# Three reorderings in the start-up of a linear-attention kernel with two feed-forward layers: Pool's products, the first weight splits, and the first half's own products

## What was changed

Three things are done. Pool's products for the next half wait until VectorE has written the near entries of this half into A at both KT steps. For half 0 the product r'k goes from Pool to VectorE, inside sum_after at L4, and Pool's rk and u products go from L2 and L3 to L4 and L5; the sum of own products goes to L6, and the join to the first KT. Of the six early splits of weight pieces, which stood one each at L5, L6 and KT, four now stand at the second KT, one at the second S and one at half 1's second Tw. The load of half 1 also waits for the new VectorE product.

```diff
--- before.py
+++ after.py
@@ -153,17 +153,20 @@
     assert done == len(USES) and len(set(PROGRAM)) == len(PROGRAM) == len(USES) + NS + sum(len(x) for x in THIRDS + LATE)
 
     N1 = 3 * F1
-    EARLY = [("a", 0, name, b) for name in ("L5", "L6", "KT") for b in range(U)]
-    AHEAD = len(EARLY)
-
-    def splits(step):
-
-        return step in EARLY or (step[:2] == ("d", 0) and step[-1] == 2)
-
-
-    SPLIT1 = {step: x for x, step in enumerate([step for step in PROGRAM if splits(step)][:N1])}
+
+    EARLY = {("a", 0, "KT", 1): 4, ("a", 0, "S", 1): 1, ("a", 1, "Tw", 1): 1}
+    AHEAD = sum(EARLY.values())
+
+    SPLIT1 = {}
+    for step in PROGRAM:
+        n = EARLY.get(step, int(step[:2] == ("d", 0) and step[-1] == 2))
+        at = sum(len(x) for x in SPLIT1.values())
+        if n and at < N1:
+            SPLIT1[step] = range(at, min(at + n, N1))
+    assert sum(len(x) for x in SPLIT1.values()) == N1
+
+
     SPLIT2 = {("d", NS - 1, "v", j + 1, 2): j for j in range(F1 - 2)}
-    assert len(SPLIT1) == N1
 
     DOWNS = F2 - 1 + B
     STEPS2 = []
@@ -254,7 +257,7 @@
 
         d_r, d_mask, d_s = (sem(n) for n in ("d_r", "d_mask", "d_s"))
         d_w, d_dots, d_near, d_diag = sem("d_w"), sem("d_dots"), sem("d_near"), sem("d_diag")
-        d_zero, d_shift = sem("d_zero"), sem("d_shift")
+        d_zero, d_shift, d_after = sem("d_zero"), sem("d_shift"), sem("d_after")
         d_h, d_lo, d_xlo, d_wlo, d_elu, d_out = (sem(n) for n in ("d_h", "d_lo", "d_xlo", "d_wlo", "d_elu", "d_out"))
 
         def wait(eng, s, value):
@@ -329,6 +332,8 @@
                 if q > 0:
                     sp.wait_ge(s_att, count("a", q - 1, "Tk", 1))
                     sp.wait_ge(p_diag, 2 * q - 1)
+                if q == 1:
+                    sp.wait_ge(d_after, 1)
                 for x, src in ((2, w), (0, r), (1, k)):
                     for b in range(U):
                         dst = nat[:, x, b * PR:(b + 1) * PR, :].rearrange("p g (e d) -> p (g e) d", e=2)[:, :, 0:D]
@@ -503,7 +508,7 @@
                     last.then_inc(p_diag, 1)
 
 
-            FIRST_TERMS = {("L1", 1): "r'k", ("L2", 1): "rk", ("L3", 1): "u"}
+            FIRST_TERMS = {("L4", 1): "rk", ("L5", 1): "u"}
 
             def next_level_k(q, li, b):
                 L = 2 ** li
@@ -532,6 +537,8 @@
                                          ALU.mult).then_inc(p_sw, 1)
                         pool.wait_ge(p_sw, 2 * q + e + 1)
                     if q + 1 < NQ:
+
+                        pool.wait_ge(d_diag, 2 * (q + 1))
                         for part in ("r'k", "rk", "u"):
                             term(q + 1, part)
                 if q == 0 and (name, b) in FIRST_TERMS:
@@ -848,8 +855,8 @@
                     split_y(step[1])
                 else:
                     layer1(*step[1:])
-                if step in SPLIT1:
-                    split_w1(SPLIT1[step])
+                for x in SPLIT1.get(step, ()):
+                    split_w1(x)
                 if step in SPLIT2:
                     split_w2(SPLIT2[step])
                 if step == ("d", NS - 1, "v", F1 - 1, 2):
@@ -884,12 +891,30 @@
                 last.then_inc(d_r, 1)
 
             def sum_after(q):
-                dve.wait_ge(p_shift, q + 1)
+                if q == 0:
+                    dve.wait_ge(nat_loaded[1], 32)
+                    dve.wait_ge(shift_loaded, 32)
+                    after = shift[:].rearrange("p g e d -> p (g e) d")
+                    tt(after, after, nat[:, 1].rearrange("p g (e d) -> p (g e) d", e=2)[:, :, 0:D], ALU.mult).then_inc(d_after, 1)
+                    dve.wait_ge(d_after, 1)
+                else:
+                    dve.wait_ge(p_shift, q)
                 nc.vector.reduce_sum(dots[:, :, 2], shift[:].rearrange("p g e d -> p (g e) d"), axis=AX.X).then_inc(d_dots, 1)
 
             def sum_own(q):
                 dve.wait_ge(p_diag, 2 * (q + 1))
                 nc.vector.reduce_sum(dots[:, :, 1], prod[:].rearrange("p g e d -> p (g e) d"), axis=AX.X).then_inc(d_shift, 1)
+
+            def near_entries(q):
+
+                if q == 0:
+                    dve.wait_ge(d_zero, 7)
+                dve.wait_ge(d_dots, q + 1)
+                dve.wait_ge(d_shift, q + 1)
+                nc.vector.tensor_scalar(near[:], dots[:, :, 1:3], even, None, ALU.mult).then_inc(d_near, 1)
+                dve.wait_ge(d_near, 2 * q + 1)
+                nc.vector.scalar_tensor_tensor(near[:], dots[:, :, 0:2], odd, near[:], ALU.mult, ALU.add
+                                               ).then_inc(d_near, 1)
 
             def attention(q, name, b):
                 hf = q % HALF
@@ -924,17 +949,11 @@
                                 masks[own, li, half].bitcast(I32).rearrange("p (i l) -> p i l", l=L).unsqueeze(1)
                                 .to_broadcast([C, 2 * G, C // (2 * L), L]),
                                 bank[own, 0:G * C].rearrange("p (x i l) -> p x i l", x=2 * G, l=L)).then_inc(d_mask, 1)
-                    if name == "L5" and b == 0:
-
-                        if q == 0:
-                            dve.wait_ge(d_zero, 7)
-                        dve.wait_ge(d_dots, q + 1)
-                        dve.wait_ge(d_shift, q + 1)
-                        nc.vector.tensor_scalar(near[:], dots[:, :, 1:3], even, None, ALU.mult).then_inc(d_near, 1)
-                        dve.wait_ge(d_near, 2 * q + 1)
-                        nc.vector.scalar_tensor_tensor(near[:], dots[:, :, 0:2], odd, near[:], ALU.mult, ALU.add
-                                                       ).then_inc(d_near, 1)
+                    if name == "L5" and b == 0 and q > 0:
+                        near_entries(q)
                 elif name == "KT":
+                    if q == 0 and b == 0:
+                        near_entries(q)
                     dve.wait_ge(a_score, (NL - NM) * (q + 1))
                     dve.wait_ge(d_near, 2 * (q + 1))
                     i = P // 2
@@ -956,7 +975,7 @@
                     tt(decay(li + 1), two[:, :, :, 0], two[:, :, :, 1], ALU.mult).then_inc(d_w, 1)
                 if (q, name, b) == (0, "L4", 0):
                     sum_after(q)
-                elif (q, name, b) == (0, "L4", 1) or (q > 0 and (name, b) == ("Tw", 1)):
+                elif (q, name, b) == (0, "L6", 1) or (q > 0 and (name, b) == ("Tw", 1)):
                     sum_own(q)
                 elif (name, b) == ("S", 1) and q + 1 < NQ:
                     sum_after(q + 1)
```

## What the kernel has to compute

```python
def _attn_ref(r, k, v, w, u):                       # batch 4, heads 8, seq 768, head_dim 48
    ...
    for t in range(S):
        kt, vt, rt, wt = (k[:, :, t], v[:, :, t], r[:, :, t], w[:, :, t])
        cur = np.einsum('bhd,bhe->bhde', u[None] * kt, vt)
        y[:, :, t] = np.einsum('bhd,bhde->bhe', rt, state + cur)
        state = wt[:, :, :, None] * state + np.einsum('bhd,bhe->bhde', kt, vt)

def _moe_ref(x, w_gate, w_val, w_out):               # 3072 tokens, 384 -> 1536 -> 384
    gate = 1.0 / (1.0 + np.exp(-(x @ w_gate)))
    val = x @ w_val
    return (gate * val @ w_out).astype(np.float32)

def _moe2_ref(x, w_in, w_out):                       # 3072 tokens, 384 -> 2048 -> 384
    h = x @ w_in
    alpha = 1.0
    g = np.where(h > 0.0, h, alpha * (np.exp(np.minimum(h, 0.0)) - 1.0))
    return (g @ w_out).astype(np.float32)

def reference(**kwargs):
    ...
    attn_out = _attn_ref(**attn_kwargs)
    x = np.ascontiguousarray(attn_out.transpose(0, 2, 1, 3)).reshape(B * S, H * D)
    x = _moe_ref(x=x, **moe_kwargs)
    return _moe2_ref(x=x, **moe2_kwargs)
```

## The kernel as it stood

| what | value |
|---|---|
| time, median of 3 | 1128.24 us |
| the profiled execution's own time | 1124.52 us |
| its span in the trace | 1122.8 us |
| mean granted TensorE clock | 0.977 |
| busy: TensorE, VectorE, ScalarE, Pool | 95%, 59%, 43%, 24% |
| chain that ended last | TensorE 85%, VectorE 8%, ScalarE 2%, SyncE's queue 1%, DMA 1% |
| 53.5 to 110 us | TensorE busy 42.0 of 56.5 us, VectorE 42.3 |
| 110 to 250 us | TensorE busy 123.8 of 140 us, VectorE 107.5 |
| 250 to 700 us | TensorE busy 449.4 of 450 us |

### Its profile

How to read it: one execution, slowest core, us unless ns; L and a number is a source line. 1 busy time by engine, 2 the same in 40 slices (tenths; PEclk the granted TensorE clock), 3 DMA queues, 4 the chain that set the end, 5 groups by cost and what they waited for, 6 DMA issues and landing times.

```text
span 1122.8 us, 19998 instructions
## 1 busy us (share of the span) xinstructions
PE 1062.5 (95%) x8124; PEld 921.1 (82%) x8124; DVE 663.4 (59%) x914; ACT 482.6 (43%) x895; POOL 268.2 (24%) x258
## 2 busy tenths in 40 slices
PE   4677789999999999999999999999999999999998
PEld 4576778878787888888787888799899999999998
DVE  6878687787948785876678433353434333343433
ACT  2535433534343344334343333464445454454543
POOL 8424162444615351624253100000000000000000
PEclk7699999999999999999999999999999999999999
DMA  7573504041213404050500051120101010010000
GB/s 142 81 134 86 96 2 68 20 65 31 39 46 51 67 2 81 17 68 5 92 5 1 5 155 57 46 82 1 57 2 57 1 43 14 1 57 1 29 1 29
DMA packets 146651, 51.44 MB, mean 46 GB/s; under 512 B 116352, under 2 KB 144256, under 8 KB 146560
## 3 DMA queue, kind: packets, MB, share of 16 engines
q1 hardware_dynamic: 146560, 50.16, 22.4%
HBM read 39.52 MB, written 9.44 MB: 44 GB/s over the span
## 4 chain that ended last, share of the span: by engine, by line
PE 85%; DVE 8%; issue 2%; ACT 2%; SPq 1%; DMA 1%; POOL 0%; DVEq 0%; POOLq 0%; ACTq 0%
PE ps L657 26%; PE ps L690 18%; PE ps L682 17%; PE ps L666 11%; PE ps L597 5%; PE ps L582 3%; PE ps L617 2%; PE ps L623 2%; DVE RKW L879 1%; DVE A L941 1%; DVE A L922 1%; DVE RKW L883 1%; DVE WS L993 1%; PE ps L603 1%; PE ps L631 1%
## 5 line engine op out<-in xcount | busy, mean ns | idle before, releaser
L657 PE MATMUL ps<-xh,WS 128*128 128x512 f32 (+1 forms) x1008 | 255.0, 372 | 19.5 <-DVE xl L968 8.0
L711 ACT ACTIVATE hh<-work 128x512 fp32r<-128x512 f32 (+1 forms) x180 | 108.6, 603 | 297.0 <-DVE work L983 215.0
L657 PEld LDWEIGHTS ps<-xh,WS 128*128 128x128 f32 x1008 | 173.1, 192 | 48.7 <-DVE WS L993 7.7
L690 PE MATMUL ps<-WS,hh 128*128 128x384 f32 x768 | 195.6, 336 | 0.6 <-DVE hl L972 0.6
L972 DVE TENSOR_TENSOR hl<-work,hh 128x512 fp32r<-128x512 f32 (+1 forms) x180 | 130.8, 727 | 96.7 <-ACT hh L711 96.2
L666 PE MATMUL ps<-hh,WS 128*128 128x512 f32 (+1 forms) x504 | 160.7, 373 | 7.1 <-DVE hl L972 7.0
L513 POOL TENSOR_TENSOR RKW<-RKW,WL 128x256 f32<-128x256 f32 x144 | 124.2, 881 | 165.7 <-PE ps L597 141.0
L1010 DVE SCALAR_TENSOR_TENSOR work<-work,ps 128x512 f32<-128x512 f32 x96 | 66.0, 687 | 165.4 <-ACT work L827 165.4
L682 PE MATMUL ps<-xh,WS 128*128 128x512 f32 x576 | 161.5, 392 | 0.0
L690 PEld LDWEIGHTS ps<-WS,hh 128*128 128x128 f32 x768 | 139.8, 188 | 8.1 <-DVE hl L972 1.1
L657 PE MATMUL ps<-xl,WS 128*128 128x512 f32 (+1 forms) x504 | 133.0, 373 | 0.0
(11 more groups left out here) (70 smaller groups left out, 1280.6 us busy)
## 6 DMA issues: line engine op xcount, KB each, us to landing
nat<-in_w_dram SPq DMA_DIRECT2D x24, 192.0 KB, 3.6
nat<-in_r_dram SPq DMA_DIRECT2D x24, 192.0 KB, 4.9
nat<-in_k_dram SPq DMA_DIRECT2D x24, 192.0 KB, 5.3
V<-in_v_dram SPq DMA_DIRECT2D x24, 192.0 KB, 4.9
x_scratch<-work SPq DMA_DIRECT2D x12, 384.0 KB, 3.3
nat<-x_scratch SPq DMA_DIRECT2D x6, 768.0 KB, 6.0
out_dram<-A SPq DMA_DIRECT2D x5, 768.0 KB, 4.3
RKW<-in_moe_w_in_dram SPq DMA_DIRECT2D x16, 192.0 KB, 2.4
```

Source lines behind the costliest of these rows:

```text
L657: last = mm(ps[:, VAL if val else GATE, t], gate_w(a, val, j, c), xp[b][:, c, t], start=(i == 0 and c == 0), stop=(i == 2 and c == KC - 1))
L690: last = mm(ps[:, ACC2 + b, 0:HD], hp[ap][:, j % 2, b * P:(b + 1) * P], down2_w(wp, j), start=(j == 0 and i == 0), stop=(j == F2 - 1 and i ...
L711: return nc.scalar.activation(o, i, ACT.Copy)
```

## On the chip

Run time went down by 0.8%.

The change makes the kernel faster: 1115.69 us against 1125.75 us, medians of ten runs each on the same chips, a ratio of 0.992 (95% interval 0.9896 to 0.9944). Six of the ten runs of the kernel after took 1113.00 to 1115.82 us and four took 1120.26 to 1122.06, which is why the interval is wide. What parts the two groups is open: the mean granted clock was 0.978 to 0.992 in the six and 0.976 to 0.992 in the four. The profile is of the first group. The profiled execution took 1114.64 us, with a span of 1112.9 us against 1122.8.

What follows compares the result with a forecast made beforehand. VectorE's queue was taken to bound the first 54 us, with TensorE full behind 250 us. Savings of 2.9 + 2.2 + 2 - 1, about 6 us, less 3 given back, left 3: 1125.1 us, range 1121.3 to 1128.5.

Steps and rivals of the forecast that it cites:

- In later halves the delayed products just slow other VectorE work: about nothing.: Halves after the start: Pool's products, made later by the wait, would only slow other VectorE work, for about no gain.
- VectorE's queue sets the pace in half 0, and about 6 us come off it up to the second Y.: Half 0, first 54 us: VectorE's queue bounds, and splits, copies and r'k together save about 6 us.
- the four splits there: VectorE's queue ahead of half 0's first KT: removing four splits of 0.55 to 0.97 us saves about 2.9 us.
- The 2.2 us for the split between the two copies: Half 0, between the two copies into A: removing one split of 2.16 us saves about 2.2 us.
- The copies' saving: Half 0's two copies into A: with Pool waiting, 2 us saved on the two.
- The term for the product r'k on VectorE: Half 0: VectorE gains the r'k product of 768 elements, costing some 1.0 us.
- I give back 3 us, which leaves 3 us: Start, up to the dense matmuls: later splits, weight loads and later Pool products return 3 of the 6 us.
- The two splits among half 1's transposes: Ahead of the dense matmuls: two moved splits still have to be done among half 1's transposes, some 1 us.
- The other reason given, weight loads ahead of the move of y: SyncE: weight loads wait for splits, take about 5 us to issue; the move can start only some 3 us earlier.
- Behind 250 us TensorE is full and the change adds nothing.: Behind 250 us: TensorE is full and gains nothing more, so the start's gain reaches the end nearly whole.
- The way to the slower side: Pool's rk and u on half 0's path, plus late half 1 products, eat 6 us and one more: 1129.3 us; slower 0.10.

## Review

### Why the prediction missed: the right direction, a third of the size, and the wrong place

**The main cause.** The gain comes from Pool's products for the next half no longer running beside VectorE instructions that TensorE waits for, in halves 1 to 3, between 54 and 208 us: the last level in half 1, the near copies in halves 2 and 3. With Pool's wait as the only edit the kernel took 1114.84 us, a ratio of 0.9897 to the kernel before, and with the wait at halves 1 to 3 alone 1116.09 us (0.991). The full change has 0.992, whose interval overlaps that of the wait alone; the full change without the wait has 0.9992, no difference. That it is contention and not order was shown by a kernel with no wait whose products covered one or two heads of 16: ratio 0.9886. TensorE's waits for Pool itself hardly changed from 54 to some 210 us (4.1 us before, 3.9 after).

Part of the gain is TensorE's clock. Behind 6.10 us of idle time in half 1 the granted clock of the kernel before was 0.50 (1.2 GHz) from 109.3 to 115.0 us; the kernel after, with 1.57 us of idle time there, had 1.00 (2.4 GHz) from 105.1 to 112.0 us. Three matmuls that took 0.52 us at 1.00 took 0.84 us at 0.50. Of the other kernels, the two that kept an idle time of 6.1 us had 0.50 and 0.57 behind it, and the three with 1.57 to 1.71 us had 1.00.

**"In later halves the delayed products just slow other VectorE work: about nothing."** This step failed, and it holds the whole gain. The prediction went from the first 54 us straight to the full TensorE behind 250 us, though in the kernel before TensorE was busy only 124.5 of the 154 us from 54 to 208. It took for granted that a microsecond of Pool's work costs VectorE the same wherever it lies. It doesn't. In half 1 of the kernel before, four multiplications of the last level took 6.25 us beside the products, a weight split stood behind them in VectorE's queue, and TensorE was idle for 6.10 us until that split was done; with the change they took 1.73 us and TensorE's idle time was 1.57 us. Behind the near copies the same products meet the update of the state, which reads the matmul's result and took 0.55 us a piece beside them as without them, and the sum (0.95 us both times); a low part still grows from 0.42 to 1.07 us there. From VectorE's split of the first layer's first input set to that of the third (the first and third dense set) the kernel before needed 165.04 us, the kernel after 154.62, so 10.4 us were gained, 7.2 of them by the state update of half 1 (119.98 - 52.35 = 67.6 us behind the first dense set before, 113.60 - 53.13 = 60.5 us after). Of these 7.2 us, 4.5 are the shorter idle time and 2.2 lie behind it: the same work took 10.6 us from the end of the idle time to the state update before (109.39 to 119.98) and 8.4 after (105.16 to 113.60), more than half of it at the lower clock in the first case. In halves 2 and 3 TensorE's waits for the near copies fell from 4.4 to 1.5 us.

The place matters more than the wait as such. With the products let go as soon as the last level was done, that level took 1.73 us too, but the products then fell on the splits, a low part (2.06 us) and the first near copy (2.08 us) of half 1. TensorE stood idle 1.58 and 2.42 us, its granted clock fell to 0.50 all the same (111.0 to 115.0 us), and the near copies of halves 2 and 3 stayed long. The kernel took 1124.74 us, a ratio of 0.9995. Its trace also has a lower granted clock from the second to the third dense set (0.92 against 0.96), whose cause is not shown.

**"VectorE's queue sets the pace in half 0, and about 6 us come off it up to the second Y."** The queue did set the pace ahead of the copies, and the four splits there were sized rightly: with the splits moved alone, the near copies came at 33.84 us in place of 36.95 (2.9 us had been counted) and the first dense split at 49.85 us in place of 52.35, ratio 0.996. The 2.2 us for the split between the two copies could not be had in full. The second Y stands in TensorE's queue behind the matmuls of the first, which take 3.4 us (39.84 to 43.25 us in the kernel after, TensorE busy throughout; 35.78 to 39.19 with the splits moved alone), and in the kernel before it began 4.1 us behind the first. So 0.7 us was all that there was between the two. The copies' saving was right too (5.0 to 2.5 us; 2 us had been counted). The term for the product r'k on VectorE, 1.0 us, failed: it took 2.57 us, while Pool's rk product, moved to the same level, ran beside it from 25.69 to 27.95 us. The chain of work that ended last in the kernel after has it:

```profile
26.28 2.50 DVE shift L898
28.80 0.06 DVE dots L902
```

Pool's u product then lay beside the last level, whose four multiplications took 3.63 us against 2.48 with the splits moved alone. So the near copies began at 38.38 us, 4.5 us later than with the splits alone, and since the first copy ended at 39.7 us, as in the kernel before (39.85), the first Y began where it had, at 39.84 us against 39.99, and the second at 43.25 against 44.07, 0.8 us earlier in place of 6. The move of half 0's own products, which the sum had priced at 1 us, eats what the moved splits give. This is read from two traces and from the ratios of a kernel with the moved products and splits and no wait (0.9992) and one with the moved splits alone (0.996); no kernel with that part alone was run.

**"I give back 3 us, which leaves 3 us" in the start.** Nothing was left: the first dense set starts 0.8 us later. The two splits among half 1's transposes, rightly counted at some 1 us (0.55 us each, at 48.73 and 50.66 us), stood ahead of it in VectorE's queue. The other reason given, weight loads ahead of the move of y, was not the one: the loads were issued by 45.96 us, and the move began at 46.59, when ScalarE had copied out the second Y (46.56). That reason fits the trace with the splits moved alone, where the loads end at 44.32 us and the move begins at 44.37.

**"Behind 250 us TensorE is full and the change adds nothing."** Right. The lead of 9.6 us at the third dense set is 9.6 us at the last, though VectorE is busy 24 us less in between; and with the wait at halves 1 to 3 alone the ratio is 0.991.

**The way to the slower side** (Pool's rk and u products on half 0's path) was real, some 3 us at the first dense set (52.76 us with both changes to half 0, 49.85 with the splits moved alone), but stood against a gain three times as large.

### What to carry to other kernels

When two engines slow each other, ask for each place of the helper's work what runs beside it there and who waits for that; the same 6 us of Pool cost TensorE some 4.5 us of idle time beside the last level (6.10 against 1.57), and behind the copies TensorE had no idle time at all while they ran (110.3 to 116.4 us). Look also at the granted clock behind a long idle time of TensorE: here half 1 of the kernel before lost 4.5 us by the idle time and 2.2 us more behind it, mostly at the lower clock. A wait that delays off-path work can be worth more than removing work from the path, but it has to be set behind the last instruction that is both slowed and waited for, and only the stage in which the bottleneck engine still idles pays. A cost read from an instruction running alone must not be used for a new place beside a neighbour: look up what the neighbour will be.

### What the runs showed of the hardware

VectorE's instructions with two operands in SBUF were slowed by Pool's multiplications beside them in these traces, and two others were not. A 64x256 multiplication took 0.42 us with Pool idle and 1.10 beside it, a 128x1024 predicated copy with mask and data in SBUF 1.32 and 2.9, a 128x256 subtraction 0.42 and 1.05; the 48x384 addition that reads a matmul's result took 0.55 and the 128x768 sum 0.95 in both cases. In half 1 of the kernel before, the four VectorE multiplications end one by one, each 0.28 us behind one of Pool's instructions: at 104.53, 106.49, 107.61 and 108.75 us against 104.25, 106.21, 107.33 and 108.47. So each of them lasted about as long as the instruction of Pool that it met, 1.10 to 2.03 us, and not a fixed factor longer. The Trainium skill, "SBUF — State Buffer", section "Who interferes with whom", says that a VectorE instruction with two SBUF inputs contends with a GpSimd instruction that reads SBUF, while one with at most one SBUF input, outside the two-port modes, and a sum along the row do not. The traces agree, with the durations just given. The same page, section "Summary: rules for kernel authors", says that the second of the two to issue is blocked until the first finishes; the ends one behind another fit that.

The recorded granted clock and the length of TensorE's instructions go together behind the idle time of half 1 and do not in the start-up. In half 1 three matmuls of 256 columns took 0.84 us at 0.50 and 0.52 at 1.00. The granted clock of TensorE from 16.0 to 36.9 us, 0.50 (1.2 GHz) in the trace of before and 1.00 (2.4 GHz) with the small products, did not move the start: the first near copy began at 36.95 us in both, and TensorE was busy 12.95 and 12.93 us in that stretch; in the 16 us ahead of it it had been busy 7.0 and 8.1 us. In the kernel after, sixteen matmuls of half 0's first Y took 1.95 us at a recorded 1.00, those of half 1's 1.08 us. Why the record and the lengths part there is not shown.
